# Routing by token tiles inside the last dense expert, with one scratch region for each expert

### What does this kernel compute?

```python
# attention: a linear recurrence over 768 steps; its output is x, 1536 tokens x 384
# first mixture, dense: 8 experts, D=384, F=1024; every token goes through every expert
for e in range(E):
    out += P[:, e:e + 1] * (np.maximum(x @ w1[e], 0.0) @ w2[e])
# second mixture, routed: each token goes through one of 8 other experts
logits = (x / (norm(x) + 1e-6)) @ (emb / (norm(emb) + 1e-6)).T / tau
expert_idx = np.argmax(logits, axis=1)
probs = np.exp(logits - logits.max(-1)); probs /= probs.sum(-1) + 1e-9
for e in range(E):
    mask = expert_idx == e
    out[mask] = gate_w[mask, None] * (np.maximum(x[mask] @ w1[e], 0.0) @ w2[e])
```

### What was edited?

The stage `route` is gone. Its work is done in the last dense expert, in units: tiles 0 to 3, tiles 4 to 7, and then tiles 8, 9, 10 and 11 one by one. The last expert's third group makes all its hidden blocks first, and then goes through its outward products tile by tile, so that tiles 8 to 11 end one after another. ACT takes the squares, the roots, the copies of the turned tokens and the exponentials; PE makes the scores token by token, with the tokens as its weights (three products of 8 columns for each tile), and also adds up the ranks, with the matrices `upper` and `ones`. The scratch holds a region of 1536 rows for each expert, so that the place of a token doesn't depend on how many tokens the experts before its own have; all regions are filled during the dense experts. The first eight routed slots are the first tile of each expert, and a table found later gives the other eleven. The weights of routed expert 0 are loaded and split within the last dense expert, and those of expert 1 are loaded there. The routed stage's reads wait for all twelve scatters. The number of slots stays 19, and slots 1 to 18 still split their weights in the routed stage.

```diff
+    LAST = E - 1
+    TAIL = (NG - 1) * KF
+    UNITS = [(0, GT), (GT, 2 * GT)] + [(t, t + 1) for t in range(2 * GT, TT)]
+    LG, RK, XT = 0, 64, P
...
+        def unit_of(t):
+            return t // GT if t < 2 * GT else t - 2 * GT + 2
+        def bank_of(t):
+            return hid[t - 2 * GT] if 2 * GT <= t < TT - 1 else logits
+        def h_buf(bufs, spare, st):
+            i = st - TAIL - HB
+            if i < 0:
+                return bufs[st % HB][:, :]
+            return spare[:, i // 2, (i % 2) * GRP:(i % 2) * GRP + GRP]
...
+        def fill(sp, e):
+            one = slice(e * REGION, (e + 1) * REGION) if isinstance(e, int) else bass.ds(e * REGION, REGION)
+            sp.dma_start(rows[one, :].rearrange("(t p) c -> p t c", p=P),
+                         filler[:, :].unsqueeze(1).broadcast_to([P, REGION // P, ROW])).then_inc(s_fill, 16)
...
-            for n in range(SLOTS):
-                sp.dma_start(rows[n * P:(n + 1) * P, :], filler[:, :]).then_inc(s_fill, 16)
-            sp.wait_ge(s_fill, 16 * SLOTS)
+            sp.dma_start(tau_col[:, :], tau.unsqueeze(0).broadcast_to([E, 1])).then_inc(s_tau, 16)
+            sp.dma_start(rows[E * REGION:E * REGION + P, :], filler[:, :]).then_inc(s_fill, 16)
+            for n in range(2):
+                fill(sp, n)
             with sp.Fori(2, E) as e:
                 sp.wait_ge(s_wlo, (e - 1) * NP)
                 load_expert(sp, w1, w2, e, raw, s_raw)
+                fill(sp, e)
+            sp.wait_ge(s_wlo, LAST * NP)
+            load_expert(sp, w1_next, w2_next, 0, raw, s_raw)
+            sp.wait_ge(s_wlo, E * NP)
+            load_expert(sp, w1_next, w2_next, 1, raw, s_raw2[0])
...
+            split(E, 0)
+            pool.wait_ge(s_fill, 16 * (E + 1))
+            for u, (a, b) in enumerate(UNITS):
+                pool.wait_ge(s_gate, u + 1)
+                pool.wait_ge(s_pos, u + 1)
+                for t in range(a, b):
+                    pool.indirect_dma_start(
+                        out=rows, out_offset=bass.IndirectOffsetOnAxis(ap=pos_i[:, t:t + 1], axis=0),
+                        in_=out[:, t, :], in_offset=None).then_inc(s_scat, 16)
...
+            def square(t):
+                act.wait_ge(s_out, LAST * AC + t + 1)
+                if t:
+                    act.wait_ge(s_ssq, t)
+                act.activation(t_sq[:, :], out[:, t, 0:DM], ACT.Square, accum_out=ssq[:, t:t + 1]).then_inc(s_ssq, 1)
+            def roots(u):
+                a, b = UNITS[u]
+                act.wait_ge(s_ssq, b)
+                act.activation(root[:, a:b], ssq[:, a:b], ACT.Sqrt).then_inc(s_root, 1)
+            def columns(t):
+                act.wait_ge(s_tr, t + 1)
+                act.activation(x_cols[t % 2][:, :], bank_of(t)[:, XT:XT + DM], ACT.Copy).then_inc(s_xt, 1)
+            def exps(u):
+                act.wait_ge(s_sh, u + 1)
+                for t in range(*UNITS[u]):
+                    ex = act.activation(expd[:, t, :], shifted[:, t, :], ACT.Exp, scale=scale[:, t:t + 1],
+                                        accum_out=esum[:, t:t + 1])
+                ex.then_inc(s_exp2, 1)
+            def last_expert(e, q):
+                for st in range(FL):
+                    n = e * FL + st
+                    act.wait_ge(s_hid, n + 1)
+                    if st < TAIL + HB:
+                        act.wait_ge(s_used, n - HB + 1)
+                    act.activation(h_buf(h_hi, x_hi, st), hid[st % HB][:, :], ACT.Relu).then_inc(s_hhi, 1)
+                    if st < NP:
+                        if st == 0:
+                            act.wait_ge(s_used, e * FL)
+                        piece(e + 1, 1 - q, st)
+                    if KF + 2 <= st < KF + 2 + GT:
+                        columns(st - KF - 2)
+                        square(st - KF - 2)
+                        if st == KF + 1 + GT:
+                            roots(0)
+                    if st == 2 * KF - 1:
+                        exps(0)
+                    if TAIL + 3 <= st < TAIL + 3 + GT:
+                        columns(st - TAIL - 3 + GT)
+                        square(st - TAIL - 3 + GT)
+                        if st == TAIL + 2 + GT:
+                            roots(1)
+                exps(1)
+                for t in range(2 * GT, TT):
+                    u = unit_of(t)
+                    square(t)
+                    roots(u)
+                    columns(t)
+                    exps(u)
...
+            def scales(u):
+                a, b = UNITS[u]
+                dve.wait_ge(s_root, u + 1)
+                done[0] = newton(dve, s_rstep, done[0], root[:, a:b], ssq[:, a:b], guess[:, a:b], quot[:, a:b])
+                rstep(dve.reciprocal(scale[:, a:b], quot[:, a:b]))
+            def choose(u):
+                a, b = UNITS[u]
+                n = b - a
+                lg = bank_of(a)[:, LG:LG + n * E].rearrange("p (t e) -> p t e", e=E)
+                dve.wait_ge(s_lg, b)
+                rstep(dve.tensor_reduce(top[:, a:b], lg, AX.X, ALU.max))
+                dve.tensor_tensor(shifted[:, a:b, :], lg, top[:, a:b].unsqueeze(2).broadcast_to([P, n, E]), ALU.subtract).then_inc(s_sh, 1)
+                dve.wait_ge(s_sh, u + 1)
+                flat = hit[:, a:b, :].rearrange("p t e -> p (t e)")
+                rstep(dve.tensor_scalar(flat, shifted[:, a:b, :].rearrange("p t e -> p (t e)"), 0.0, None, ALU.is_ge))
+                rstep(dve.tensor_tensor_scan(order[:, 0:n * E], again[:, 0:n * E], flat, 0.0, ALU.mult, ALU.add))
+                dve.scalar_tensor_tensor(flat, order[:, 0:n * E], 1.0, flat, ALU.is_equal, ALU.mult).then_inc(s_hit, 1)
+            def weigh(u):
+                a, b = UNITS[u]
+                dve.wait_ge(s_exp2, u + 1)
+                rstep(dve.tensor_scalar(esum[:, a:b], esum[:, a:b], 1e-9, None, ALU.add))
+                dve.reciprocal(out[:, a:b, DM], esum[:, a:b]).then_inc(s_gate, 1)
+            def locate(u):
+                a, b = UNITS[u]
+                n = b - a
+                dve.wait_ge(s_hit, u + 1)
+                dve.wait_ge(s_rank, u + 1)
+                rstep(dve.tensor_tensor(place[:, 0:n * E], bank_of(a)[:, RK:RK + n * E], hit[:, a:b, :].rearrange("p t e -> p (t e)"), ALU.mult))
+                rstep(dve.tensor_reduce(pos[:, a:b], place[:, 0:n * E].rearrange("p (t e) -> p t e", e=E), AX.X, ALU.add))
+                dve.tensor_copy(pos_i[:, a:b], pos[:, a:b]).then_inc(s_pos, 1)
+                if n > 1:
+                    rstep(dve.tensor_reduce(new_hits[:, :], hit[:, a:b, :].rearrange("p t e -> p e t"), AX.X, ALU.add))
+                    dve.tensor_tensor(seen[u + 1][:, :], seen[u][:, :], new_hits[:, :], ALU.add).then_inc(s_seen, 1)
+                else:
+                    dve.tensor_tensor(seen[u + 1][:, :], seen[u][:, :], hit[:, a, :], ALU.add).then_inc(s_seen, 1)
+                dve.wait_ge(s_seen, u + 1)
+            def tail_add(t):
+                j = t - 2 * GT
+                dve.wait_ge(s_out, LAST * AC + t - AC + 1)
+                dve.wait_ge(s_tacc, j + 1)
+                dve.scalar_tensor_tensor(out[:, t, 0:DM], acc[j][:, 0:DM], probs[:, t + LAST * TT:t + LAST * TT + 1],
+                                         out[:, t, 0:DM], ALU.mult, ALU.add).then_inc(s_out, 1)
+            def last_expert(e):
+                for st in range(FL):
+                    n = e * FL + st
+                    dve.wait_ge(s_hhi, n + 1)
+                    dve.scalar_tensor_tensor(h_buf(h_lo, x_lo, st), hid[st % HB][:, :], 0.0,
+                                             h_buf(h_hi, x_hi, st).bitcast(F32), ALU.max, ALU.subtract).then_inc(s_hlo, 1)
+                    if st == KF or st == TAIL:
+                        add(e, st // KF - 1)
+                    if st == 2 * KF - 2:
+                        dve.wait_ge(s_rconst, 11)
+                        scales(0)
+                        choose(0)
+                    if st == 2 * KF - 1:
+                        weigh(0)
+                        locate(0)
+                scales(1)
+                choose(1)
+                weigh(1)
+                locate(1)
+                tail_add(2 * GT)
+                for t in range(2 * GT, TT):
+                    u = unit_of(t)
+                    scales(u)
+                    choose(u)
+                    if t + 1 < TT:
+                        tail_add(t + 1)
+                    weigh(u)
+                    locate(u)
...
+                dve.wait_ge(s_tot, 1)
+                rstep(dve.tensor_tensor(enough[:, :, :], logits[0:1, RK + E:RK + 2 * E].unsqueeze(2).broadcast_to([1, E, EXTRA]),
+                                        limit[:, :, :], ALU.is_gt))
+                rstep(dve.tensor_reduce(tiles[:, :], enough[:, :, :], AX.X, ALU.add))
...
+                dve.tensor_scalar(slot_expert[:, E:SLOTS], slot_f[:, :], float(E - 1), None, ALU.min).then_inc(experts_known, 1)
```

(222 more changed lines are left out.)

236 lines of the change are left out of this document (40 added, 196 removed).

### What did one profiled run look like?

How to read it: one execution, slowest core, us unless ns; L and a number is a source line. 1 busy time by engine, 2 the same in 40 slices (tenths; PEclk the granted TensorE clock), 3 DMA queues, 4 the chain that set the end, 5 groups by cost and what they waited for, 6 DMA issues and landing times. The chain is left out here.

```text
span 1220.6 us, 18206 instructions
## 1 busy us (share of the span) xinstructions
PE 1152.3 (94%) x6862; PEld 1024.9 (84%) x6862; DVE 506.7 (42%) x881; ACT 424.8 (35%) x860; POOL 228.2 (19%) x229
## 2 busy tenths in 40 slices
PE   6998899999999999999999999999999953999997
PEld 5887769899999998999999899999999822899997
DVE  6777555221222222222212222222222253999996
ACT  4655342212212211211221221222111133988884
POOL 4555252102202201210220220121000013010001
PEclk9889899999999999999999999999999975999999
DMA  9620060200020030020002002000000017999991
GB/s 227 124 59 15 2 204 25 102 2 1 1 104 1 1 104 2 1 104 1 1 16 88 2 1 104 1 1 1 1 1 1 1 65 288 368 374 361 368 354 63
DMA packets 97285, 107.91 MB, mean 88 GB/s; under 512 B 53033, under 2 KB 85710, under 8 KB 97216
## 3 DMA queue, kind: packets, MB, share of 16 engines
q1 hardware_dynamic: 95232, 102.15, 25.3%
q0 software_dynamic: 1984, 4.75, 1.0%
HBM read 98.37 MB, written 9.89 MB: 89 GB/s over the span
## 5 line engine op out<-in xcount | busy, mean ns | idle before, releaser
L809 DVE SCALAR_TENSOR_TENSOR h_lo<-hid,h_hi 128x512 fp32r<-128x512 f32 x192 | 132.8, 691 | 571.9 <-ACT h_hi L745 571.9
L745 ACT ACTIVATE h_hi<-hid 128x512 fp32r<-128x512 f32 x192 | 115.0, 599 | 633.9 <-PE hid L859 633.9
L872 PE MATMUL acc<-w_hi,h_hi 128*128 128x384 f32 x768 | 260.4, 339 | 0.0
L872 PE MATMUL acc<-w_hi,h_lo 128*128 128x384 f32 x768 | 260.1, 339 | 0.0
L872 PE MATMUL acc<-w_lo,h_hi 128*128 128x384 f32 x768 | 259.4, 338 | 0.0
L859 PE MATMUL hid<-x_hi,w_lo 128*128 128x512 f32 x576 | 227.6, 395 | 0.0
L859 PE MATMUL hid<-x_lo,w_hi 128*128 128x512 f32 x576 | 227.3, 395 | 0.0
L859 PE MATMUL hid<-x_hi,w_hi 128*128 128x512 f32 x576 | 226.7, 394 | 0.4 <-issue 0.4
L721 POOL TENSOR_TENSOR w_lo<-raw,w_hi 128x384 fp32r<-128x384 f32 x112 | 114.8, 1026 | 556.1 <-ACT w_hi L737 556.1
L872 PEld LDWEIGHTS acc<-w_lo,h_hi 128*128 128x128 f32 x768 | 144.1, 188 | 8.9
L872 PEld LDWEIGHTS acc<-w_hi,h_hi 128*128 128x128 f32 x768 | 144.1, 188 | 8.1
(11 more groups left out here) (214 smaller groups left out, 1282.1 us busy)
## 6 DMA issues: line engine op xcount, KB each, us to landing
raw<-in_moe_w SPq DMA_DIRECT2D x54, 1536.0 KB, 8.9
rows<-filler SPq DMA_DIRECT2D x19, 194.0 KB, 9.1
m_x<-rows SPq DMA_DIRECT2D x19, 194.0 KB, 5.0
spread_w<-in_w SPq DMA_DIRECT2D x16, 144.0 KB, 3.2
spread_r<-in_r SPq DMA_DIRECT2D x16, 144.0 KB, 2.9
spread_k<-in_k SPq DMA_DIRECT2D x16, 144.0 KB, 3.0
v_sb<-in_v SPq DMA_DIRECT2D x16, 144.0 KB, 3.4
out_y<-m_y,m_token POOLq DMA_INDIRECT x19, 6.9
```

What stands on the lines that cost most here:

```text
L745: act.activation(h_hi[st % HB][:, :], hid[st % HB][:, :], ACT.Relu).then_inc(s_hhi, 1)
L809: dve.scalar_tensor_tensor(h_lo[st % HB][:, :], hid[st % HB][:, :], 0.0, h_hi[st % HB][:, :].bitcast(F32), ALU.max, ALU.subtract).then_inc ...
L872: mm = pe.matmul(acc[j][:, 0:DM], a[st % HB][:, j * P:(j + 1) * P], b[q][1][:, f * DM:(f + 1) * DM], start=(f == 0 and x == 0), stop=(f == ...
```

### What were the times without the change?

| what | value |
|---|---|
| median of 3 runs | 1227.06 us (1222.53 to 1227.62) |
| profiled execution | 1222.38 us, span 1220.6 us |
| PE busy over the span | 1152.3 us (94%) |
| DVE, ACT, POOL busy | 506.7, 424.8, 228.2 us |

### Faster or slower?

New time over old: 0.9924, so faster.

The changed kernel takes 1215.02 us (median of 4 runs, 1214.25 to 1216.67); the kernel before took 1226.22 us in the same comparison. The ratio is 0.9924, with a 95% interval of 0.9901 to 0.9946: faster by 0.8%, about 9 us by the ratio (7 to 12 us by its interval); the two medians are 11.2 us apart. The profiled execution took 1214.65 us, with a span of 1212.9 us, 7.7 us less than that of before.

The account below looks back on a forecast made before the run. PE was taken to bound the kernel before and after. The gap gives 33 us and costs 22, so 11 us are gained, and pre-split weights give about 1 us more: 1215 us, range 1204 to 1230.

Parts of the forecast that it names:

- The gap: Between the last dense product and the first routed one: 18 us left in place of 51, so 33 us gained.
- The price in PE's stream: In the last dense expert: routing's work and waits on PE make the last dense product end some 22 us later.
- one wait of 3 us: At the rank of tiles 4 to 7, PE waits some 3 us for DVE.
- A score: On PE in the full dense stream: three products of 8 columns with six weight loads, about 0.8 to 1.1 us a tile.
- a turned tile: On PE in the last dense expert: turning one tile of tokens costs 0.33 us.
- 33 - 22 + 1: Whole kernel, in us: the gap gives 33, the later last dense product costs 22, the early weights give about 1.
- the early weights: Routed slots 0 and 1: pre-split weights give about 1 us, since slot 1 then waits for no load.
- the 9 us of a slot: Routed stage, rival when expert 1's weights are fetched there: whole stage about 9 us later, 1224 us; no chance given.
- The strongest way to the other side: Last four dense tiles: waits lower the granted clock, their 17 us of products double, about 1234 us; no separate chance given.
- the chain of DVE and ACT: In the tail tiles: squares, Newton steps, choice and two table swaps take about 6 us a tile, near PE's 5.7 us.

### Why was the prediction right?

The prediction was 1215 us, with a range of 1204 to 1230 us, and the kernel took 1215.0 us. The kernel before took 1226.2 us beside it, and the ratio is 0.9924 (0.9901 to 0.9946). The main cause of the gain is that routing now runs beside the last dense expert's products and its scatters leave as their tiles' places are known: the gap from the last dense product to the first routed one fell from 51 us to 16.6 us, while the last dense product came 26.3 us later. With the routing put back behind the last dense product, and everything else of the change kept, the kernel took 1238.0 us, 1.0% more than the kernel before in the same comparison (1221.7 us there); with all twelve scatters held until the last tile's place was known, it took 1228.2 us, 0.5% more. Each of the two takes away the whole gain.

**The gap.** The prediction said that 18 us would be left of 51: about 8 us of add, square, root, score, choice, rank and place of the last tile, 1 us to its scatter, and 8.8 us from there to the first routed product, as before. Measured were 8.4 us from the product's end to the scatter's issue (1002.7 to 1011.05 us) and 8.3 us from there to the first routed product (1019.32 us): 16.6 us. That held, and it held because it was built from the chain of one tile and not from the whole stage.

**The price in PE's stream.** The prediction gave 22 us: PE's own work, most of about 19 us, and one wait of 3 us. It was 26.3 us. The work was sized well enough: what the waits and the clock below leave of the 26.3 us is some 16 us. A score was given 0.8 to 1.1 us and takes 0.69 us from start to start of what follows it at full clock (0.59 where the score waits for nothing just before), a turned tile 0.25 to 0.3 us, the rank of four tiles 1.7 us at full clock. The waits were mis-sized. The one wait of 3 us is there, at 2.6 us, but PE also waits 1.07 us at each of four scores (tiles 4 to 7), a term that the prediction didn't have, because ACT takes the copy of the turned tile only behind the relu of the hidden block that PE has just made. And behind these idle times the granted clock fell, to 0.88 and 0.77 in the windows of 970 to 990 us: the rank's products took 3.4 us and nine dense products 0.32 us each in place of 0.175. That is 4.3 + 2.6 us of waits and about 3 us by the clock, some 10 us where 3 were predicted. With ACT's copies made one stage earlier, the four waits were gone, the last dense product came 6.8 us sooner and so did the end, and the kernel took 1210.2 us. So what the routing puts into PE's stream costs what it lasts, waits included, and 7 of the 26 us were avoidable by the order of ACT's work.

**The errors and the spread.** By the traces, counted from the same point of the dense stage, the gain is 8.3 us, where the prediction's terms gave 12 (33 - 22 + 1). Three terms were off: the gap closed 34.2 us and not 33, the price was 26.3 us and not 22, and the early weights brought 0.2 us and not 1. That the time agrees so closely is partly the spread of the kernel before: it took 1222.5 to 1227.6 us in the runs beside the changed kernel, its profiled run was its fastest one, and in 13 later runs its median was 1221.7 us, against which the changed kernel gains 6.7 us and not 11. The direction and the mechanism are shown by the experiments; that the third digit fits is luck.

**The weights of the first two routed experts.** The prediction gave them 1 us, as slot 1 would wait for no load. Slot 1 indeed no longer waits for a load, but from the first product of slot 0 to the first of slot 1 it was 10.3 us before and 10.1 us after: 0.2 us. Slot 0 takes about as long as the fetch beside it: its 18 hidden products take 7.26 us, most of them at half clock (0.50 from 1020 to 1025 us), where a later slot's take 4.20. With expert 1's weights fetched in the routed stage, the kernel took 1215.7 us, and its trace shows the end 1.8 us later. One load less in a stage whose DMA is full doesn't bring the 9 us of a slot, because the routed stage is PE's chain, 9.6 us a slot, before and after (4.20, 0.33 and 4.17 us, and 0.87 us of turned hidden blocks). The weights of expert 0 were not tried alone; PE's last wait ahead of slot 0 is for the tokens, before and after, and not for weights.

**The strongest way to the other side** was that the clock stays down through the last four tiles, for about 1234 us (17 us of products doubled, on 1215, are 1232). It did fall, but for some 7 us, around the rank of tiles 4 to 7 and the first products of tile 8; tiles 9 to 11 ran at a granted clock of 1.00, with products 0.175 us apart. It did not come true because PE doesn't wait in these tiles: each takes 5.6 us, which is PE's own pace, and DVE waits for PE in it (0.42 us for the score of tile 9 and 0.17 us for the last product of tile 10, below). The prediction had put the two close together, 6 us for the chain of DVE and ACT against 5.7 us for PE; that the chain came out the shorter was not sure beforehand. With all routing put behind the last dense product the same units ran at 0.50 throughout, and a score's products took 1.45 us in place of 0.73 to 0.83.

DVE's two waits for PE (timeline, DVE, the changed kernel):

```profile
996.03 0.17 DVE L1022 TENSOR_REDUCE top<-hid 128x1 f32<-128x8 f32 x1 [0.42 <-PE hid L1179]
...
997.18 0.62 DVE L1057 SCALAR_TENSOR_TENSOR x_tok<-acc,probs,x_tok 128x384 f32<-128x384 f32 x1 [0.17 <-PE acc L1227]
```

ACT's part in one unit, as it ran beside the dense products of the next tile (timeline, ACT, the changed kernel):

```profile
992.25 0.52 ACT L866 ACTIVATE t_sq<-x_tok 128x384 f32<-128x384 f32 x1 [1.01 <-DVE x_tok L1057]
992.68 0.19 ACT L866 ACTIVATION_READ_ACCUMULATOR t_sq<-x_tok 128x1 f32 x1
992.88 1.28 ACT L871 ACT_TABLE_LOAD   x1
994.17 0.20 ACT L871 ACTIVATE root<-ssq 128x1 f32<-128x1 f32 x1
...
994.78 1.28 ACT L881 ACT_TABLE_LOAD   x1
996.43 0.30 ACT L881 ACTIVATE expd<-shifted,scale 128x8 f32<-128x8 f32 x1 [0.37 <-DVE shifted L1023]
...
997.83 0.52 ACT L866 ACTIVATE t_sq<-x_tok 128x384 f32<-128x384 f32 x1 [1.00 <-DVE x_tok L1057]
```

From square to square are 5.58 us, and 2.56 of them are the two table loads, the price of roots and exponentials in turns, tile by tile. Since PE sets the pace here, they cost nothing in these tiles; behind the last one they lie in the gap. The Trainium skill, page "ScalarE: Activation LUTs", section "What ACT_TABLE_LOAD costs", gives 1283 ns for the load and 1380 ns more for a drain with each switch. The trace agrees with the first figure (1.28 us), and not with the second here: the root starts 1.29 us after the load starts, and the load starts as the square's read-out ends.

Not tried was what the half clock behind the last dense product costs, since that needs other products in the idle time. The last score's products take 1.45 us there; how much of the remaining 16.6 us the clock is stays open, and so does what it costs in slot 0 behind them.

### What carries over to other kernels?

Work moved into a full engine's stream is not hidden but exchanged: price it as what it adds there, waits included, against the serial chain that it takes away, and what is left of that chain is the path of the last tile alone. For a chain with a queue at its end (here 1.27 us a scatter) the exchange pays only if each tile's result is final when the tile ends, so look for the global step (here, the counts of all tokens) that must be taken out first. After such a move read the full engine's waits one by one: a copy placed one stage late behind a relu cost 4.3 us here, and nearly 7 with the clock.

### What did the runs show of the hardware?

Short idle times in an otherwise full PE were enough for its clock to fall, the longest of them 2.6 us. In 960 to 970 us PE was busy 7.86 of 10 us and still at 1.00; in the next windows, with the last of the 1.07 us waits and the one of 2.6 us, it was at 0.88 and 0.77. With the copies made earlier only the 2.6 us were left, and the same two windows were at 0.83 and 1.00: about half as long at the lower clock. The Trainium skill, page "TensorE: Matmul & The Clock Gate", section "Part 1: The HAM clock gate", gives two states of this gate, the lower one at half of the full rate. The rows agree: the granted clock was 1.00 from 990 to 1000 us and 0.50 from 1010 to 1020 us, and at the lower level the dense products started 0.32 us apart in place of 0.175, somewhat less than twice as far.

The largest spread between runs lies outside the change. DVE's adds of the first dense group came between 203.4 and 212.8 us in the six profiles (of the kernel before, the changed one and the four experiments), though the code ahead of them hardly differs; in the slowest, the granted clock from 100 to 200 us was 0.81, and 0.91 in the fastest. From there to the first adds of the last dense expert all needed 669.9 to 670.7 us. Differences of 1% are better read from a common point of the trace than from spans.
